# Attention scores taken two tiles at a time, one guard and reciprocal for each two, and a longer ring of hidden tiles

### What does this kernel compute?

```python
scores = where(causal, -1e9, q @ k.T / sqrt(64))
a = exp(scores - scores.max(-1)); a /= a.sum(-1) + 1e-9
local = a @ v
q_p = where(q > 0, q, exp(q) - 1) + 1                       # phi
mem_out = (q_p @ M_prev) / ((q_p * z_prev).sum(-1) + 1e-6)
g = 1 / (1 + exp(-beta))
x = g * mem_out + (1 - g) * local                            # 2304 x 512
h = x @ w_in                                                 # 2304 x 2048
x = where(h >= 1, h, where(h <= -1, 0, (h + 1)**2 / 4)) @ w_out
h = x @ w2_in
out = (max(h, 0) + alpha * min(h, 0)) @ w2_out
```

### Which lines change?

The order of each engine's list in the attention is rewritten. VectorE's guard and reciprocal, once per tile inside `normalise`, become one step, `invert`, for two tiles (five times a pair instead of nine), which waits for the second tile's exponential. Wide and narrow pairs get lists of their own. In narrow pairs TensorE's 48 fill matmuls stand at other places: twelve follow the first turn, ahead of the scores of tiles 6 and 7. In wide pairs `make_phi` of the next pair stands between the products of tiles 5 and 6, and at the start of the kernel `make_gate` stands ahead of the scores and `make_phi(0)` after the first two products. The load of beta is issued one place earlier. The ring of hidden tiles has six places instead of four; the two more lie where a gap was, and the first load into them waits for the end of the first layer. Left out of the diff: GpSimd's list, which does its work for pairs 0 and 1 in a prologue in the same order but one, the helper `wide(p)`, the allocation of the ring, and the replacement of `h_in[...]` by `h_in(n, t)`.

```diff
@@ -78,7 +79,7 @@
 LEFT = STEPS * FED
 STAGE = 4
 G_RING = 3
-H_RING = 4
+H_RING = 6
 LAG = 3
...
@@ -306,8 +311,8 @@
 
                 load_k(0)
                 load_q(0)
+                sp.dma_start(beta_in[:, 0:H], beta.partition_broadcast(P)).then_inc(s_beta, 16)
                 load_q_nat(0)
-                sp.dma_start(beta_in[:, 0:H], beta.partition_broadcast(P)).then_inc(s_beta, 16)
                 load_z(0)
                 load_k(1)
                 load_q(1)
...
@@ -504,60 +511,76 @@
                 round_q(0)
                 act.wait_ge(s_beta, 16)
                 act.activation(beta_exp[:, 0:H], beta_in[:, 0:H], ACT.Exp, scale=-1.0).then_inc(s_gate, 1)
+                act.wait_ge(s_zero, 1)
+                exps(0, 0)
+                exps(0, 1)
+                exps(0, 2)
+                exps(0, 3)
                 exp_neg(0)
-                act.wait_ge(s_zero, 1)
-                for i in range(4):
-                    exps(0, i)
                 round_k(1)
                 exps(0, 4)
+                exps(0, 5)
                 round_q(1)
-                exps(0, 5)
-                exp_neg(1)
                 for p in range(PAIRS):
                     ahead, two_ahead = live(p + 1), live(p + 2)
-                    wide = p + 1 < HP
-                    prT_out(p, 0)
                     filled(p, -1)
-                    exps(p, 6)
-                    prT_out(p, 1)
-                    exps(p, 7)
-                    if p == 0:
-                        phi_out(0)
-                        tails_out(-1)
-                    prT_out(p, 2)
-                    exps(p, 8)
-                    filled(p, 0)
-                    prT_out(p, 3)
-                    if ahead and wide:
-                        exps(p + 1, 0)
-                    round_x(p, 0)
-                    if two_ahead:
-                        round_k(p + 2)
-                    prT_out(p, 4)
-                    if ahead and wide:
-                        exps(p + 1, 1)
-                    filled(p, 1)
-                    prT_out(p, 5)
-                    if ahead and not wide:
+                    if not wide(p):
+                        exps(p, 4)
+                        prT_out(p, 0)
+                        exps(p, 5)
+                        filled(p, 0)
+                        exps(p, 6)
+                        prT_out(p, 1)
+                        exps(p, 7)
+                        prT_out(p, 2)
+                        round_x(p, 0)
+                        exps(p, 8)
+                        prT_out(p, 3)
+                        filled(p, 1)
+                        if two_ahead:
+                            round_k(p + 2)
+                        prT_out(p, 4)
+                    else:
+                        prT_out(p, 0)
+                        exps(p, 6)
+                        exps(p, 7)
+                        prT_out(p, 1)
+                        if p == 0:
+                            phi_out(0)
+                            tails_out(-1)
+                            exp_neg(1)
+                        prT_out(p, 2)
+                        exps(p, 8)
+                        prT_out(p, 3)
+                        if wide(p + 1):
+                            exps(p + 1, 0)
+                            exps(p + 1, 1)
+                        round_x(p, 0)
+                        if two_ahead:
+                            round_k(p + 2)
+                        prT_out(p, 4)
+                    if ahead and not wide(p + 1):
                         exps(p + 1, 0)
                         exps(p + 1, 1)
+                    prT_out(p, 5)
+                    if wide(p + 1):
+                        exps(p + 1, 2)
+                        exps(p + 1, 3)
                     if ahead:
                         phi_out(p + 1)
                     tails_out(p)
                     filled(p, 2)
-                    if ahead:
-                        exps(p + 1, 2)
                     if two_ahead:
                         round_q(p + 2)
-                    if ahead:
+                    if ahead and not wide(p + 1):
+                        exps(p + 1, 2)
                         exps(p + 1, 3)
+                    if wide(p + 1):
+                        exps(p + 1, 4)
+                        exps(p + 1, 5)
+                    round_x(p, 1)
                     if two_ahead:
                         exp_neg(p + 2)
-                    if ahead:
-                        exps(p + 1, 4)
-                    round_x(p, 1)
-                    if ahead:
-                        exps(p + 1, 5)
 
             def attend_vector(dve):
                 dve.memset(prob[:, PROB_AT[NT] - TAIL:PROB_AT[NT]], 0.0).then_inc(s_zero, 1)
...
@@ -611,16 +634,20 @@
                     dve.wait_ge(s_score, NT * p + i + 1)
                     dve.tensor_reduce(low[:, i:i + 1], score(p, i), AX.X, ALU.max, negate=True).then_inc(s_low, 1)
 
+
+                def invert(p, g):
+                    at = 2 * (GROUPS * p + g)
+                    t = slice(2 * g, min(2 * g + 2, NT))
+                    dve.wait_ge(s_exp, NT * p + min(2 * g + 2, NT))
+                    dve.tensor_scalar(total_eps[:, t], total[:, t], 1e-9, None, ALU.add).then_inc(s_inv, 1)
+                    dve.wait_ge(s_inv, at + 1)
+                    dve.reciprocal(total_inv[:, t], total_eps[:, t]).then_inc(s_inv, 1)
+                    dve.wait_ge(s_inv, at + 2)
+
                 def normalise(p, i):
-                    at = 2 * (NT * p + i)
                     a = TILES[i][0]
                     h = p % HP if a is None else 2 * (p % HP) + a
                     column = rest2[:, h:h + 1] if a is None else rest[:, h:h + 1]
-                    dve.wait_ge(s_exp, NT * p + i + 1)
-                    dve.tensor_scalar(total_eps[:, i:i + 1], total[:, i:i + 1], 1e-9, None, ALU.add).then_inc(s_inv, 1)
-                    dve.wait_ge(s_inv, at + 1)
-                    dve.reciprocal(total_inv[:, i:i + 1], total_eps[:, i:i + 1]).then_inc(s_inv, 1)
-                    dve.wait_ge(s_inv, at + 2)
                     if i == 0 and p > 0:
                         dve.wait_ge(s_turn, USE[2, p - 1] + 1)
                     if i == 6 and p > 0:
...
@@ -634,47 +661,76 @@
                     dve.tensor_tensor(x_lo[:, p % HP, at:at + n], psum[:, 5, 0:n],
                                       x_hi[:, p % HP, at:at + n].bitcast(F32), ALU.subtract).then_inc(s_xlo, 1)
 
+                def both(p, g, step):
+                    step(p, 2 * g)
+                    step(p, 2 * g + 1)
+
                 rest_of_first_q()
+                make_gate()
+                both(0, 0, lows)
+                both(0, 1, lows)
+                invert(0, 0)
+                both(0, 0, normalise)
                 make_phi(0)
-                make_gate()
-                lows(0, 0)
-                lows(0, 1)
-                for i in range(2, 5):
-                    normalise(0, i - 2)
-                    lows(0, i)
+                lows(0, 4)
+                invert(0, 1)
+                normalise(0, 2)
+                lows(0, 5)
+                normalise(0, 3)
                 make_norm(0)
-                normalise(0, 3)
-                lows(0, 5)
-                make_phi(1)
                 for p in range(PAIRS):
                     ahead, two_ahead = live(p + 1), live(p + 2)
-                    wide = p + 1 < HP
-                    normalise(p, 4)
-                    lows(p, 6)
-                    normalise(p, 5)
-                    lows(p, 7)
-                    normalise(p, 6)
-                    lows(p, 8)
-                    normalise(p, 7)
-                    if ahead and wide:
-                        lows(p + 1, 0)
-                    normalise(p, 8)
+                    if wide(p):
+                        both(p, 3, lows)
+                        if p > 0:
+                            rest_of_x(p - 1, 1)
+                        invert(p, 2)
+                        both(p, 2, normalise)
+                        make_phi(p + 1)
+                        invert(p, 3)
+                        normalise(p, 6)
+                        lows(p, 8)
+                        normalise(p, 7)
+                        if wide(p + 1):
+                            both(p + 1, 0, lows)
+                        invert(p, 4)
+                        normalise(p, 8)
+                        make_norm(p + 1)
+                        rest_of_x(p, 0)
+                    else:
+                        both(p, 2, lows)
+                        invert(p, 2)
+                        both(p, 2, normalise)
+                        both(p, 3, lows)
+                        if ahead:
+                            make_norm(p + 1)
+                        invert(p, 3)
+                        both(p, 3, normalise)
+                        rest_of_x(p, 0)
+                        lows(p, 8)
+                        invert(p, 4)
+                        normalise(p, 8)
```

(148 more changed lines are left out.)

### What did one profiled run look like?

How to read it: one execution, slowest core, us unless ns; L and a number is a source line. 1 busy time by engine, 2 the same in 40 slices (tenths; PEclk the granted TensorE clock), 3 DMA queues, 4 the chain that set the end, 5 groups by cost and what they waited for, 6 DMA issues and landing times.

```text
span 1069.4 us, 14636 instructions
## 1 busy us (share of the span) xinstructions
PE 1009.2 (94%) x5424; PEld 809.3 (76%) x5424; DVE 564.5 (53%) x1196; ACT 409.7 (38%) x881; POOL 229.9 (21%) x220
## 2 busy tenths in 40 slices
PE   3777999999999999999999999999999999999998
PEld 2554776666767678888988877888888888888897
DVE  5687665665556540036587878433433443353443
ACT  3565555555555542244566554111211211211121
POOL 5456444222332106500022235400000000000000
PEclk9898999999999999999999999999999999999999
DMA  5223343233332116633254434100100100010010
GB/s 161 96 73 123 104 124 111 93 99 106 94 103 82 55 50 186 194 112 87 96 174 148 148 99 138 50 1 1 40 1 1 40 1 1 1 40 1 1 40 21
DMA packets 48838, 82.76 MB, mean 77 GB/s; under 512 B 5504, under 2 KB 13696, under 8 KB 48768
## 3 DMA queue, kind: packets, MB, share of 16 engines
q1 hardware_dynamic: 48768, 81.82, 24.2%
HBM read 58.21 MB, written 23.59 MB: 76 GB/s over the span
## 4 chain that ended last, share of the span: by engine, by line
PE 78%; DVE 12%; ACT 3%; DMA 3%; issue 2%; POOL 1%; SPq 0%; ACTq 0%; POOLq 0%
PE psum L1044 18%; PE psum L1025 18%; PE psum L173 14%; PE psum L1022 13%; DVE prob L628 3%; DVE low L612 3%; PE psum L711 3%; DMA h_in<-spill 2%; PE psum L723 2%; PE psum L765 2%; PE psum L772 2%; PE psum L701 2%; PE psum L755 2%; DVE phi L588 1%; ACT psum L456 1%
## 5 line engine op out<-in xcount | busy, mean ns | idle before, releaser
L933 ACT ACTIVATE g_hi<-h_in 128x512 fp32r<-128x512 f32 (+1 forms) x160 | 93.6, 585 | 347.0 <-PE psum L1025 271.5
L938 DVE TENSOR_TENSOR g_lo<-h_in,g_hi 128x512 fp32r<-128x512 f32 (+1 forms) x160 | 108.3, 677 | 150.2 <-ACT g_hi L933 150.1
L173 PE MATMUL psum<-x_hi,wa_hi 128*128 128x512 f32 (+1 forms) x320 | 125.6, 393 | 1.2 <-ACT stage L145 1.2
L173 PE MATMUL psum<-x_hi,wa_lo 128*128 128x512 f32 (+1 forms) x320 | 126.3, 395 | 0.0
L612 DVE TENSOR_REDUCE low<-psum 128x1 f32<-128x128 f32 (+2 forms) x144 | 73.1, 515 | 99.8 <-PE psum L715 79.0
L456 ACT ACTIVATE psum<-psum,low 128x128 f32<-128x128 f32 (+2 forms) x144 | 75.6, 525 | 127.5 <-DVE low L612 127.5
L1022 PE MATMUL psum<-g_hi,wb_hi 128*128 128x512 f32 (+1 forms) x320 | 118.7, 371 | 4.1 <-DVE g_lo L938 2.4
L173 PE MATMUL psum<-x_lo,wa_hi 128*128 128x512 f32 (+1 forms) x320 | 121.0, 378 | 0.0
L1022 PE MATMUL psum<-g_hi,wb_lo 128*128 128x512 f32 (+1 forms) x320 | 117.8, 368 | 0.0
L1022 PE MATMUL psum<-g_lo,wb_hi 128*128 128x512 f32 (+1 forms) x320 | 117.7, 368 | 0.0
L1044 PE MATMUL psum<-x_hi,wa_lo 128*128 128x512 f32 (+1 forms) x320 | 117.7, 368 | 0.0
(11 more groups left out here) (100 smaller groups left out, 1733.5 us busy)
## 6 DMA issues: line engine op xcount, KB each, us to landing
spill<-stage SPq DMA_DIRECT2D x64, 256.0 KB, 2.1
h_in<-spill SPq DMA_DIRECT2D x64, 256.0 KB, 2.6
w_stage<-in_w_out SPq DMA_DIRECT2D x32, 256.0 KB, 3.0
q_raw<-in_qT SPq DMA_DIRECT2D x16, 320.0 KB, 3.2
q_nat<-in_q_nat SPq DMA_DIRECT2D x16, 320.0 KB, 2.9
v_nat<-in_v_nat SPq DMA_DIRECT2D x16, 320.0 KB, 3.1
k_raw<-in_kT SPq DMA_DIRECT2D x16, 288.0 KB, 3.0
w_in_stage<-in_w_in SPq DMA_DIRECT2D x16, 256.0 KB, 2.8
```

Source lines behind the costliest of these rows:

```text
L173: mm = pe.matmul(hid1(n), w[:, f, c * P:c * P + P], x[:, c, at:at + t], start=step == 0, stop=step == STEPS - 1)
L933: act.activation(g_hi[:, n % G_RING, 0:t], h_in[:, n % H_RING, 0:t], ACT.Copy).then_inc(s_ghi, 1)
L938: dve.tensor_tensor(g_lo[:, n % G_RING, 0:t], h_in[:, n % H_RING, 0:t], g_hi[:, n % G_RING, 0:t].bitcast(F32), ALU.subtract).then_inc(s_gl ...
```

### How fast was the old version?

| | |
|---|---|
| median of three runs | 1073.24 us |
| the profiled execution's own time | 1071.21 us |
| its span in the trace | 1069.4 us |
| TensorE busy | 1009.2 us (94%) |
| VectorE busy | 564.5 us (53%) |
| ScalarE busy | 409.7 us (38%) |
| GpSimd busy | 229.9 us (21%) |
| wide pairs | about 0 to 105 us |
| narrow pairs | about 105 to 400 us |

### What was predicted before the run?

TensorE was taken to bound the narrow pairs, the chain of maximum, exponential, reciprocal and product the wide ones. Terms summed to 20 us, from 1073 to 1053 us; allowing for new waits it predicted 1056 us, range 1045 to 1068.

### Did it help?

The kernel now needs 2.4% less time.

The changed kernel took 1045.63 us at the median (1045.3 to 1046.25): 0.9758 of the time before (95% interval 0.9735 to 0.9780), about 26 us less. The kernel before is taken here with a fourth run beside the three, at a median of 1071.70 us. The forecast was 1056 us, 17 us less.

What follows compares the result with a forecast made beforehand.

Steps and rivals of the forecast that it cites:

- the term for the wide pairs: Four wide pairs: fewer guards and reciprocals plus less VectorE waiting, 3 us a pair, about 11 us with the transition.
- the term for the narrow pairs: Narrow pairs, TensorE's wait ahead of scores of tiles 6 and 7: twelve pairs at 0.6 us give 7 us.
- the longer ring: Projection: the longer ring removes at most part of its 2.4 us of waiting, counted as 1 us.
- sharing saves 1.5 us a pair on the wide pairs' chain: Wide pairs: four guards and reciprocals fewer a pair, 0.37 us each, save 1.5 us a pair on the chain.
- the wide pairs and the start give 13 us: Wide pairs with transition, about 11 us, and gate before scores at the start, 1 to 2 us; together 13 us.
- half of the narrow pairs' wait remains, 0.6 us a pair gained: Narrow pairs: about half of the 1.26 us wait ahead of scores of tiles 6 and 7 remains; 0.6 us gained each.
- twelve matmuls now stand in front of those scores: Narrow pairs: twelve matmuls now precede the scores of tiles 6 and 7, leaving about half of the 1.26 us wait.
- the shared reciprocal might hold up the first tile of each two and make the kernel slower: Narrow pairs: three scores waits each some 0.5 us longer, 18 us over twelve pairs, 1078 us; chance of slower 0.07.

### Why the forecast had the side right and the terms wrong

The main cause of the 26 us is the new order of the lists, not the smaller number of operations. With the new orders and the old nine guards and reciprocals a pair, the kernel took 1036.72 us, 0.9698 of the time before; with the shared guards and reciprocals in the old orders it took 1098.53 us, 1.0279. So the orders are worth some 32 us (with them GpSimd's prologue and the earlier load of beta, which were not tried alone), and the sharing costs 6 us in the new orders and 29 us in the old. The side was right and the median of 1045.63 us lies in the stated range, but at its fast end, 0.6 us inside. Part of that is luck: the term for the wide pairs came near its size for another reason and with one part of the wrong sign, the term for the narrow pairs was half of what was measured, and the longer ring gave nothing.

- **That sharing saves 1.5 us a pair on the wide pairs' chain: wrong, and in sign.** The forecast counted 0.37 us for each guard and reciprocal removed. Undoing the sharing made the start and the wide pairs 3.2 us shorter (first matmul of the first layer at 87.8 us instead of 91.0) and a narrow pair 0.35 us shorter. The step counted busy time and left out that the first tile of two must wait for the second one's exponential (VectorE waits 1.32 us for it in a narrow pair), and that the shared guard can be held up while GpSimd runs: eight guards of the changed kernel were, by 4.5 us in all, all of them before 90 us.
- **That the wide pairs and the start give 13 us: near in size (10.5 us), for another reason.** VectorE had waited 5.0 us for TensorE's scores over three wide pairs, and waited 0.9 us after the change, because TensorE makes four of the five groups of scores ahead instead of three. With that one group made late again, the first layer's matmuls started at 96.6 us: 5.6 of the 10.5 us hang on it. The other 4.9 us, the net of the other orders and of the sharing, were not taken apart.
- **That half of the narrow pairs' wait remains, 0.6 us a pair gained: mis-sized.** A pair went from 24.99 to 23.85 us, 1.14 us, which over twelve pairs is 13.7 us and not 7; the wait ahead of the scores of tiles 6 and 7 went from 1.26 to 0.27 us, and that ahead of tile 8, 0.17 us, vanished. The reason given, that the shared reciprocal keeps part of the wait, is right in kind: with a reciprocal for each tile no wait was left and the pair took 23.50 us.
- **That twelve matmuls now stand in front of those scores: true, but ten had stood there already** (six behind the scores of tiles 4 and 5, four behind the first turn), which the forecast did not count. From the end of those scores to the end of the last fill matmul it was 2.82 us before and 3.21 us after, 0.39 us of the 1.00 us that the wait lost. The other 0.62 us came from VectorE's list: the product of tile 4, for which these scores wait, ended 4.05 us after the start of that tile's maximum before and 3.43 us after, since the product of tile 3 and phi (0.81 us) no longer stand in between. With a reciprocal for each tile it was 1.89 us. Covering alone did not give more: with eighteen matmuls there in the old lists the kernel took 1077.28 us, 1.0084 of the time before, the wait being 1.26 us at a turn and 0.58 us ahead of tile 8 instead; with four there in the new lists it waited 2.10 us a pair and took 1084.08 us.
- **That the longer ring gives 1 us: nothing.** The projection lasted 204.1 us before and 204.8 us after, and with four places in the changed kernel 204.1 us, at the same time in all.
- **That the shared reciprocal might hold up the first tile of each two and make the kernel slower: the mechanism is real.** Sharing alone, in the old orders, cost 29 us, more than the 18 us that the forecast feared. But the hold-up is not all of that: in its timeline about 1.0 us of the 2.36 us that a narrow pair lost is a guard that lasted 1.16 us while GpSimd ran, which the forecast did not have. In the new orders the sharing costs 6 us; in their narrow pairs, where no guard was stretched, it costs 0.35 us a pair.

### What carries over to other kernels?

Sharing a small operation between two tiles trades its busy time for a wait on the later input: price the wait first, by the row of what released it, and try the reorder and the sharing apart. Here the reorder carried the whole gain and the sharing took some of it back. Count the fill work between a step and the one that depends on it over the whole list, not at the line that a diff shows; its amount is fixed, so a longer cover at one place is a shorter one at another; here more than half of what the wait lost came from a shorter chain. Where one engine's list sets the pace, look whether its inputs are ready before it asks: one group of scores made earlier was worth half of the gain in the wide pairs.

### What did the runs show of the hardware?

**A guard of two columns can be held up by GpSimd, one of one column was not.** The guards of the changed kernel, by line (ns, shortest/median/longest):

```profile
L642 DVE TENSOR_SCALAR total_eps<-total x80: 142/169/978, 10.0 to 366.1; 128x2 f32<-128x2 f32 x64, 128x1 f32<-128x1 f32 x16
```

and of the same kernel with a guard for each tile:

```profile
L647 DVE TENSOR_SCALAR total_eps<-total x144: 142/146/156, 9.9 to 358.6; 128x1 f32<-128x1 f32 x144
```

A stretched one in the changed kernel's timeline:

```profile
48.53 1.26 POOL L388 TENSOR_TENSOR phi<-phi,norm_gate 128x640 f32<-128x640 f32 x1 [1.97 <-DVE norm_gate L628]
...
48.84 0.98 DVE L642 TENSOR_SCALAR total_eps<-total 128x2 f32<-128x2 f32 x1
```

It ends at 49.82 us, just behind GpSimd's instruction at 49.79. Eight of the 64 guards of two columns were stretched, to 0.35 to 0.98 us, all before 90 us and 4.5 us in all above 0.17 us each; in the old orders with sharing eleven of the twelve narrow pairs had one of 1.15 us or more. In these two kernels 27 guards of two columns began with more than 0.16 us left of a GpSimd instruction, and every one ended 0.02 to 0.03 us behind that instruction. Of the 144 guards of one column 64 began in the same way, and none lasted over 0.156 us. The reciprocals of two columns were not stretched either (at most 0.17 us). No run changed the guard's shape alone, so the share of this in the sharing's cost is read from these rows, not isolated. The Trainium skill, "SBUF — State Buffer", section "Who interferes with whom", says that VectorE and GpSimd share a pair of ports, held for a whole instruction, and that a tensor_scalar can take it in its two-port modes. The Trainium skill, "VectorE: DVE Perf Modes", section "What auto-detection actually checks", ties such a mode to operands in SBUF with even or equal outermost dimensions. The traces agree for two columns (0.98 us, and 1.16 us); that one column (at most 0.156 us in 144 guards) stays clear they show too.

**Behind a wait of 2.10 us in each pair TensorE's clock was lower, nearly every time.** With eight of the twelve fill matmuls put behind the scores of tiles 6 and 7, TensorE ran no matmul for 2.10 us ahead of them. Behind 11 of the 12 such waits the granted clock was the lower of its two levels, 1.2 GHz (0.50 from 202.9 to 206.2 us); behind that of the first narrow pair, 2.56 us, it was 1.00 (94.7 to 98.5 us). With waits of 1.26 us in the kernel before it stayed at 1.00 from the second narrow pair on; in the old lists with eighteen matmuls ahead of the scores one of twelve such waits had the lower level behind it (0.50 from 135.8 to 139.1 us). So the length of the wait alone does not say whether the clock falls, and these runs do not show what does. A pair lost 3.55 us, of which the longer wait is 1.83 us.
